# A SiLU gate computed by one ScalarE activation instead of a sigmoid and a VectorE product

### What is the reference?

```python
def _moe2_ref(x, w_gate, w_val, w_out) -> np.ndarray:
    g = x @ w_gate
    silu = g * (1.0 / (1.0 + np.exp(-g)))
    val = x @ w_val
    return (silu * val @ w_out).astype(np.float32)
```

### What was edited?

The activation of ScalarE becomes SiLU in place of sigmoid, and writes gate times sigmoid of the gate to `u_sb` at once. The VectorE product with the gate (`dve_gate`) and its semaphore `gs_done` are gone; the product with the value waits for the activation directly. The order of all other instructions stays.

```diff
-        sg_done, gs_done, uv_done = sem("sg_done"), sem("gs_done"), sem("uv_done")
+        sg_done, uv_done = sem("sg_done"), sem("uv_done")
...
-        def dve_gate(dve, n, i):
-
-            f = u_order(n)[i]
-            w = WIDTHS2[VISITS[ITEMS[n][0]][1]]
-            g = gv_sb[:, 0, f, 0:w] if is_wide(ITEMS[n][0]) else bank_of(n, f)[:, 0:w]
-            dve.wait_ge(sg_done, 2 * n + i + 1)
-            nc.vector.tensor_tensor(u_sb[:, f, u_cols(n)], g, u_sb[:, f, u_cols(n)], ALU.mult).then_inc(gs_done, 1)
-
         def dve_value(dve, n, i):
...
-            dve.wait_ge(gs_done, 2 * n + i + 1)
+            dve.wait_ge(sg_done, 2 * n + i + 1)
...
                     dve_c12(dve, n)
-                    dve_gate(dve, n, 0)
                     dve_value(dve, n, 0)
-                    dve_gate(dve, n, 1)
                     dve_value(dve, n, 1)
...
-                    dve_gate(dve, n, 0)
                     dve_value(dve, n, 0)
                     dve_u_low(dve, n, 0)
-                    dve_gate(dve, n, 1)
                     dve_value(dve, n, 1)
                     dve_u_low(dve, n, 1)
...
-            nc.scalar.activation(u_sb[:, f, u_cols(n)], g, ACT.Sigmoid).then_inc(sg_done, 1)
+            nc.scalar.activation(u_sb[:, f, u_cols(n)], g, ACT.Silu).then_inc(sg_done, 1)
```

More of the change, by code:

```diff
@@ L1142, in act_p1, with act_silu @@
             nc.scalar.activation(p1_sb[:, :, :], of_bank(n, "p1"), ACT.Copy).then_inc(sum_done["p1"], 1)
-        def act_sigmoid(act, n, i):
+        def act_silu(act, n, i):
             wide, w = is_wide(ITEMS[n][0]), WIDTHS2[VISITS[ITEMS[n][0]][1]]
@@ L1246, in _ @@
                         act_blocks_high(act, v + 1, range(len(x_parts(v + 1))))
-                    act_sigmoid(act, n, 0)
-                    act_sigmoid(act, n, 1)
+                    act_silu(act, n, 0)
+                    act_silu(act, n, 1)
                     act_u_high(act, n, 0)
```

### Where does the old version spend its time?

One profiled execution on the slowest core, in us unless ns is written; L12 is line 12 of the kernel. 1 busy time (PEld: TensorE's weight loads), 2 busy tenths in 40 slices (PEclk: granted clock), 3 DMA queues, 4 the chain that ended last, 5 costly groups with the idle time before them and its releaser, 6 DMA issues.

```text
span 978.2 us, 20229 instructions
## 1 busy us (share of the span) xinstructions
PE 962.4 (98%) x7916; PEld 909.4 (93%) x7917; DVE 633.4 (65%) x1424; ACT 386.1 (39%) x1026; POOL 163.7 (17%) x210
## 2 busy tenths in 40 slices
PE   8999999999999999999999999999999999999998
PEld 5889999999999999999999889999999889999998
DVE  7887755665655665555368586646768957767653
ACT  5776554444444443433334523232324421322221
POOL 7304510004000000000008720000009810000000
PEclk9999999999999999999999999999999999999999
DMA  8545521125111210200223201112023132120202
GB/s 246 187 126 108 102 57 43 32 70 102 34 32 48 60 47 26 71 26 6 83 80 108 77 22 44 45 44 66 1 87 131 45 106 87 44 86 23 87 1 86
DMA packets 55661, 67.88 MB, mean 69 GB/s; under 512 B 6760, under 2 KB 37832, under 8 KB 55568
## 3 DMA queue, kind: packets, MB, share of 16 engines
q1 hardware_dynamic: 48112, 62.67, 20.5%
q0 software_dynamic: 6816, 3.55, 2.7%
q10 hardware_dynamic: 640, 0.39, 0.2%
HBM read 52.42 MB, written 14.16 MB: 68 GB/s over the span
## 4 chain that ended last, share of the span: by engine, by line
PE 85%; DVE 7%; ACT 4%; issue 2%; DMA 2%; ACTq 0%; SPq 0%; DVEq 0%
PE bank L574 26%; PE bank L575 25%; PE bank L576 25%; PE bank L538 2%; PE bank L523 2%; PE bank L502 1%; PE bank L560 1%; DVE u_sb L927 1%; ACT weights L1113 1%; PE bank L514 1%; ACT gv_hl L1119 1%; DMA q_sb<-qT 1%; DVE u_hl L947 1%; DMA w_raw<-w 1%; DVE weights L795 1%
## 5 line engine op out<-in xcount | busy, mean ns | idle before, releaser
L574 PE MATMUL bank<-x_hl,gv_hl 128*128 128x256 f32 x768 | 218.3, 284 | 6.1 <-DVE u_sb L886 3.9
L575 PE MATMUL bank<-x_hl,gv_hl 128*128 128x256 f32 x768 | 217.8, 284 | 0.0
L576 PE MATMUL bank<-x_hl,gv_hl 128*128 128x256 f32 x768 | 217.8, 284 | 0.0
L574 PEld LDWEIGHTS bank<-x_hl,gv_hl 128*128 128x128 f32 x768 | 147.8, 192 | 8.2 <-DVE u_sb L886 4.8
L1314 POOL TENSOR_TENSOR gv_hl<-gv_raw,gv_hl 128x256 fp32r<-128x256 f32 x84 | 74.5, 922 | 454.5 <-ACT gv_hl L1119 454.5
L574 PE MATMUL bank<-x_hl,weights 128*128 128x384 f32 (+1 forms) x448 | 147.2, 329 | 2.0 <-DVE weights L795 1.7
L575 PEld LDWEIGHTS bank<-x_hl,gv_hl 128*128 128x128 f32 x768 | 147.9, 193 | 0.9
L574 PE MATMUL bank<-g_hl,weights 128*128 128x384 f32 (+1 forms) x448 | 147.7, 330 | 0.2 <-DVE g_hl L829 0.2
L576 PEld LDWEIGHTS bank<-x_hl,gv_hl 128*128 128x128 f32 x768 | 147.9, 193 | 0.0
L575 PE MATMUL bank<-x_hl,weights 128*128 128x384 f32 (+1 forms) x448 | 143.4, 320 | 0.0
L576 PE MATMUL bank<-g_hl,weights 128*128 128x384 f32 (+1 forms) x448 | 143.3, 320 | 0.0
(11 more groups left out here) (128 smaller groups left out, 1633.3 us busy)
## 6 DMA issues: line engine op xcount, KB each, us to landing
landing<-w SPq DMA_DIRECT2D x32, 256.0 KB, 4.6
x_raw<-yT_scratch SPq DMA_DIRECT2D x14, 512.0 KB, 4.3
v_win<-v_windows SPq DMA_DIRECT2D x46, 105.0 KB
q_sb<-qT SPq DMA_DIRECT2D x88, 48.0 KB, 2.2
partT_scratch<-out_sb SPq DMA_DIRECT2D x16, 256.0 KB, 2.2
out_sb<-partT_scratch SPq DMA_DIRECT2D x4, 1024.0 KB, 5.1
outT<-out_sb SPq DMA_DIRECT2D x16, 256.0 KB, 2.1
k_sb<-kT SPq DMA_DIRECT2D x14, 288.0 KB, 3.4
```

What stands on the lines that cost most here:

```text
L574: nc.tensor.matmul(out, w_hi, x_hi, start=first, stop=False)
L575: nc.tensor.matmul(out, w_hi, x_lo, start=False, stop=False)
L576: return nc.tensor.matmul(out, w_lo, x_hi, start=False, stop=last)
```

### What were the times without the change?

| quantity | value |
|---|---|
| median of 3 runs | 981.3 us (979.92 to 983.23) |
| profiled execution, its own time | 980.14 us |
| span of the profiled execution | 978.2 us |
| TensorE matmul busy | 962.4 us (98%) |
| VectorE busy | 633.4 us (65%) |
| ScalarE busy | 386.1 us (39%) |
| GpSimd busy | 163.7 us (17%) |
| mean granted TensorE clock | 0.998 |

### Did it help?

New time over old: 0.994, so faster.

The kernel after takes 975.4 us (median of 7 runs, 973.05 to 977.49) against 981.3 us before: ratio 0.994, 95% interval 0.9923 to 0.9957, faster by 5.9 us.

What follows compares the result with a forecast made beforehand. TensorE was taken to bound the second feed-forward stage; gains of 1.9 us in the first item and 2.8 us from three other waits sum to 4.7 us, so 981.3 - 4.7 = 976.6 us, range 974.8 to 980.3 us.

Steps and rivals of the forecast that it cites:

- At most the 6.2 us of TensorE's waits can be won: Second feed-forward stage: of roughly 45 us of deleted VectorE work at most 6.2 us can reach the time.
- In the first item 1.9 us are gained: First wait for line 886: p1 copy about 0.8 us sooner, sum about 1.9 us sooner; gain 1.9 us.
- The other three waits are 2.8 us and go: Other three TensorE waits for line 886: each shorter than two deleted products, so all vanish, 2.8 us together.
- A shorter pause might give a few tenths by the clock: Stretch from 556 to 568 us, mean granted clock 0.86: a shorter pause might give a few tenths more.
- The activation is the same pass, and its table load stays one load: ScalarE's activation: same pass over the same tile, and the table load of 1.28 us stays one load.
- The rival: ScalarE reloads tables at 1.28 us around each of 60 activations, ending near 1000 us; slower was given 0.06.
- The tail gains nothing: Tail of the kernel: no gain, since TensorE runs there without a wait.

### Why was the prediction right, and one term too small?

The main cause: TensorE bounds this stage, busy for 98% of the span. The stage is worked through in 30 items, and in each of them a chain of ScalarE and VectorE steps, with the deleted product in it, comes before what frees PSUM banks for TensorE: ScalarE's copy of the product p1, and VectorE's sum of the product u2 (line 886). In the kernel before, TensorE waited for these in the chains of only four items: 0, and 14, 15 and 16, around the change from the first sweep over the tokens to the second. With an equal product put back in item 0 alone and in items 13 to 16 alone, the time at full clock (executions with a mean granted clock of 1.00) rose from 973.6 us by 1.8 and 3.9 us; with it put back in the other 25 items nothing was lost that can be seen (974.1 us). The gain of the change is 979.4 - 973.6 = 5.8 us at full clock and 5.9 us in the medians of all runs. How the 5.8 us are split is less sure, since only two executions of the kernel after ran at full clock; the medians of all executions rose by 1.8 and 2.3 us.

- **At most the 6.2 us of TensorE's waits can be won, and the rest of the VectorE work is hidden.** The bound was the right way to think, and 5.9 us were won of 37.9 us less VectorE work. The 60 products were put at roughly 45 us; the trace before has 36.1 us for the 48 wide ones and 5.1 us for the 12 narrow ones, 41.2 us. The sum didn't use that number. As a bound it was not strict: a wait costs more than its row shows, see below. A kernel with all 60 products and the sigmoid, that only multiplies gate by value while ScalarE computes, took 975.25 us. So work on VectorE outside the chain was free here.
- **In the first item 1.9 us are gained.** The traces show 2.26 us, and the product put back there cost 1.8 us at full clock. The size was about right. Two steps in it were not. The p1 copy was to come 0.8 us sooner and to leave a wait of 1.5 us; it came 1.13 us sooner and left 1.1 us, since the value product in front of it also took less, 0.75 us and not 1.10. And I had the wait of 1.1 us for the sum of line 886 vanish there; it stayed, at 1.2 us. I had TensorE come to it 0.8 us sooner, and it came 2.3 us sooner: 1.1 us by the p1 copy, and nearly all the rest because its twelve matmuls between the two waits started 0.21 us apart before, at half clock, and 0.12 us apart after. The time at which TensorE could go on was set by the chain alone, so TensorE's earlier arrival didn't reach the gain.
- **The other three waits are 2.8 us and go.** They went, but were worth 3.5 us in the traces. This is the term that was too small: 0.7 of the 1.1 us between the forecast gain of 4.7 us and the 5.8 us of the traces; the other 0.4 us are in the first item. The wait in the trace is counted from the modelled end of the last matmul, 0.28 us after its start, while in a running stream the next starts after 0.12 us; and the next matmul after the first behind a wait starts 0.22 us later and not 0.12. In the kernel before, at one of these waits:

```profile
761.11 0.28 PE L576 MATMUL bank<-x_hl,gv_hl 128*128 128x256 f32 x1
762.32 0.39 PE L574 MATMUL bank<-x_hl,gv_hl 128*128 128x256 f32 x1 [0.93 <-DVE u_sb L886]
762.54 0.28 PE L575 MATMUL bank<-x_hl,gv_hl 128*128 128x256 f32 x1
```

  Two steps take 1.43 us instead of 0.24, so 1.19 us are lost where the row shows 0.93. For the three waits that makes 1.19 + 1.07 + 1.30 = 3.56 us, against 2.77 us in the rows.
- **A shorter pause might give a few tenths by the clock.** The clock did change: in the profile before, the granted clock was 0.50 from about 560.3 to 563.7 us, right behind a pause of 2.25 us, and after the change, with pauses of 1.1 and 1.2 us, it stayed at 1.00. But in that execution the slow matmuls ended in the second wait, which they only made shorter. The gain doesn't come from the clock: among executions at full clock it is 5.8 us too, by eight executions of the kernel before and two of the kernel after.
- **The activation is the same pass, and its table load stays one load.** 48 wide SiLU took 626 ns each, as the sigmoids did, and the 12 narrow ones 379 against 378 ns; one load of 1.28 us stands in front of the first in both traces. SiLU with the old product behind it took 980.8 us, ratio 1.000. The Trainium skill, "ScalarE: Activation LUTs", section "Step-by-step: what each stage is for", has the cost per element the same for every function; the trace agrees for these two. The rival, a reload around each activation and a time near 1000 us, did not come: ScalarE went from SiLU to a copy 36 times behind the one load, with no reload. The Trainium skill, "ScalarE: Activation LUTs", section "Table sets: the hidden batching unit", says that cheap functions, copy among them, are in every set; the trace agrees.
- **The tail gains nothing.** From the last sum into `out_sb` to the end of the span it is about 2.6 us in both traces.

### What carries over to other kernels?

When one engine is busy for 98% of the span, the worth of a deleted instruction on another engine is read from the bound engine's waits: list them, follow each back, and add up only the instructions that stand in those chains. Here at most ten of 60 products made the whole gain, and reordering was worth nearly as much as deleting: with all 60 products kept, but in the wide items made while VectorE waits for the activation, the kernel took 975.25 us, and with the bank releases of item 0 and the table load moved forward 971.3 us. So what frees a buffer for the bound engine goes ahead of the long chain, and a table load goes to a place where its engine is idle. Price a wait by the starts of the instructions around it, not by its idle row.

### What did the runs show of the hardware?

- The granted clock doesn't fall at a fixed place after a pause. In three profiled kernels TensorE paused for 2.2 or 2.3 us in item 0's chain; the clock fell to 0.50 right at its end (kernel before), about 5.2 us after it, and 1.2 us after the pause that followed (product in item 0 alone), and about 0.5 us after it (product everywhere). With the product in item 0 alone the 3.4 us at half clock fell on busy time and not into a wait, and cost about 1.5 us: the stage was 3.8 us longer than in the kernel after, of which the waits explain 2.3. Executions of the kernel before with a mean clock of 1.00 exist too, 8 of 38; they have no trace, but a stretch at half clock like that of the profiled one, 3.4 us, lowered its mean to 0.998, so the same chain doesn't seem to bring the drop each time. What decides it is open.
- In the seven profiled kernels whose pauses in this stage were at most 1.3 us, or that had none, the granted clock didn't drop from 540 us until the last sum into `out_sb`.
- The table load taken out of the chain, by a SiLU on eight columns made earlier where ScalarE is idle, gained 1.4 us of stage length, about its own 1.28 us in the trace. The Trainium skill, "ScalarE: Activation LUTs", section "What ACT_TABLE_LOAD costs", has 1283 ns for the load and a drain beside it, 2.66 us together. The trace agrees on the load; a further cost doesn't show here: the first SiLU starts 0.01 us after the load's end.
